# Separate signals for the running sums of ln|a| and of the angle, and a new order of the first twenty attention turns

### What is the reference?

```python
def _attn_ref(q, k, v, a_re, a_im):          # B, H, S, D = 4, 8, 768, 48
    mag = np.sqrt(a_re * a_re + a_im * a_im)
    scale = np.minimum(mag, 0.999) / (mag + 1e-06)
    a_re_n, a_im_n = (a_re * scale, a_im * scale)
    for t in range(S):
        new_re = ar * S_re - ai * S_im
        new_im = ar * S_im + ai * S_re
        kv = np.einsum('bhd,bhe->bhde', k[:, :, t], v[:, :, t])
        S_re, S_im = (new_re + kv, new_im)
        y[:, :, t] = np.einsum('bhd,bhde->bhe', q[:, :, t], S_re)
...
    x = _moe_ref(x=x, **moe_kwargs)          # 3072 tokens, 384 wide, 8 experts of 1024
    return _moe2_ref(x=x, **moe2_kwargs)     # 384 -> 1536 -> 384, silu(gate) * val
```

### Which lines change?

The call `cumulate` becomes two, `cumulate_ln` and `cumulate_angle`, each with its own waits and its own signal: the exponentials wait for the first alone, the fractions of a turn for the second. On PE the wait for all of GpSimd's constants becomes a wait for the two triangles, and the waits for the other constants move to where these are used. The lists of calls for the first twenty turns are put in another order on PE, DVE, ACT and SP, and slightly on POOL. The code of the loop behind them is the same, but for the two calls.

```diff
-        c_lt = sem("cumulated_in_psum")
+        c_Lt = sem("cumulated_ln_in_psum")
+        c_lt = sem("cumulated_angle_in_psum")
...
+        POOL_TRIANGLES = 4
...
             decay(3)
             pool.wait_ge(c_prod, 4)
             decay(4)
+            move_state(0)
             decay(5)
-            move_state(0)
-            move_state(1)
             pool.wait_ge(c_prod, 5)
             decay(6)
             decay(7)
             decay(8)
             pool.wait_ge(c_prod, 7)
             decay(9)
-            decay(10)
+            move_state(1)
             move_state(2)
             move_state(3)
             move_state(4)
+            decay(10)
             pool.wait_ge(c_prod, 8)
             decay(11)
...
+            def load_router():
+                sp.wait_ge(s_pc, POOL_REC)
+                for half in range(2):
+                    sp.dma_start(mix[half * HALF:half * HALF + D, :, D2:MIX],
+                                 moe_w_gate.rearrange("(j f d) e -> f d j e", f=2, d=D)[half]).then_inc(c_mix, 16)
+
+            load_a(0, 1)
             load_a(0, 0, (0,))
-            load_a(0, 1)
+            keep_turns(0, 0)
             load_qk(0, 0)
+            load_a(1, 1)
             load_a(1, 0)
-            load_a(1, 1)
+            load_v(0)
             load_qk(0, 1)
-            load_qk(0, 2)
-            keep_turns(0, 0)
-            load_qk(0, 3)
-            load_v(0)
-            load_qk(1, 0)
             load_a(2, 0)
             load_a(2, 1)
             keep_turns(0, 1)
+            load_qk(1, 0)
+            load_qk(0, 2)
+            load_router()
+            load_qk(1, 2)
+            load_qk(0, 3)
+            load_qk(1, 1)
+            load_qk(1, 3)
             spread_decay(0)
-            sp.wait_ge(s_pc, POOL_REC)
-            for half in range(2):
-                sp.dma_start(mix[half * HALF:half * HALF + D, :, D2:MIX],
-                             moe_w_gate.rearrange("(j f d) e -> f d j e", f=2, d=D)[half]).then_inc(c_mix, 16)
-            for b in range(1, B):
-                load_qk(1, b)
             load_v(1)
...
-            nc.vector.memset(psum[:, 6, :], 0.0).then_inc(c_y0, 1)
             square_re(0)
+            square_re(1)
             mag2(0)
             lowest_re(0)
+            ratio(0)
+            lowest_re(1)
+            ln_a(0)
+            mag2(1)
             highest_im(0)
-            ratio(0)
-            ln_a(0)
+            fraction(0)
             highest_im(1)
-            square_re(1)
-            lowest_re(1)
-            mag2(1)
-            fraction(0)
+            fraction(1)
+            ln_a(1)
             ratio(1)
-            fraction(1)
-            lowest_re(2)
-            ln_a(1)
-            ratio(2)
             rotate(0)
             square_re(2)
             fraction(2)
+            lowest_re(2)
+            fraction(3)
+            mag2(2)
             rotate(1)
-            mag2(2)
+            mask(0)
+            mask(1)
+            ratio(2)
+            nc.vector.memset(psum[:, 6, :], 0.0).then_inc(c_y0, 1)
+            add_carry(1)
+            add_kv(0)
+            lowest_re(3)
+            rotate(2)
+            fraction(4)
             highest_im(2)
-            fraction(3)
-            mask(0)
-            lowest_re(3)
-            mask(1)
-            add_carry(1)
-            rotate(2)
-            add_kv(0)
+            mask(2)
+            mask(3)
             ln_a(2)
             sum_logits(0)
...
                 act_e.wait_ge(c_low, k + 1)
+                if k < 2:
+                    act_e.wait_ge(c_lnre, k + 1)
...
-                act_e.wait_ge(c_lt, n + 1)
+                act_e.wait_ge(c_Lt, n + 1)
...
+                if at == 1:
+                    act_e.wait_ge(s_pc, POOL_REC)
...
             ln_exp_tables()
+            ln_re(0)
             square_im(0)
-            ln_re(0)
+            inverse_re(0)
+            square_im(1)
             ln_mag2(0)
-            inverse_re(0)
             inverse_mag(0)
             correction(0)
             trig_tables()
             angle(0)
             ln_exp_tables()
+            ln_mag2(1)
             ln_re(1)
-            square_im(1)
             decays(0)
+            inverse_mag(1)
             inverse_re(1)
-            ln_mag2(1)
-            inverse_mag(1)
+            decays(1)
             correction(1)
-            decays(1)
-            ln_re(2)
-            inverse_re(2)
             trig_tables()
-            act_e.wait_ge(s_pc, POOL_REC)
             trig(0, 0)
             angle(1)
-            angle(2)
             ln_exp_tables()
             decays(2)
+            ln_re(2)
             evacuate(0)
+            inverse_re(2)
             square_im(2)
-            decays(3)
             evacuate(1)
             ln_mag2(2)
+            decays(3)
+            trig_tables()
+            angle(2)
+            evacuate(2)
+            take_yT(0)
+            trig(0, 1)
+            evacuate(3)
+            ln_exp_tables()
             inverse_mag(2)
-            trig_tables()
-            evacuate(2)
-            trig(0, 1)
-            ln_exp_tables()
-            evacuate(3)
             correction(2)
-            take_yT(0)
-            ln_re(3)
             evacuate(4)
...
-            def cumulate(n, routed):
+            def cumulate_ln(n, routed):
                 m, b = divmod(n, B)
-                k = piece_of(n)
-                pe.wait_ge(c_L, k + 1)
+                if n == 0:
+                    pe.wait_ge(s_pc, POOL_TRIANGLES)
+                pe.wait_ge(c_L, piece_of(n) + 1)
+                after(pe, c_ex, n)
+                after(pe, c_rlc, routed)
+                nc.tensor.matmul(psum[:, 0, 0:DM], causal[:], la[:, m % 3, b], start=True, stop=True).then_inc(c_Lt, 1)
+
+            def cumulate_angle(n):
+                m, b = divmod(n, B)
+                if n == 0:
+                    pe.wait_ge(s_pc, POOL_TRIANGLES)
                 if m == 0:
-                    pe.wait_ge(c_th, k + 1)
+                    pe.wait_ge(c_th, piece_of(n) + 1)
                 else:
                     pe.wait_ge(c_car, m)
-                after(pe, c_ex, n)
-                after(pe, c_rlc, routed)
-                nc.tensor.matmul(psum[:, 0, 0:DM], causal[:], la[:, m % 3, b], start=True, stop=True)
                 after(pe, c_fr, n)
                 nc.tensor.matmul(psum[:, 1, 0:DM], cum_t[:], lb[:, m % 3, b], start=True, stop=True).then_inc(c_lt, 1)
 
@@ -1770,6 +1785,8 @@
 
             def transpose(u):
                 n, g = divmod(u, 2)
+                if u == 0:
+                    pe.wait_ge(s_pc, POOL_REC)
                 pe.wait_ge(c_prod, n + 1)
                 after(pe, c_tev, u)
                 for hh in range(HG):
@@ -1832,105 +1849,119 @@
                 nc.tensor.matmul(at, ones[:, 0:P], ahead[:, t0:t1].rearrange("p t e -> p (t e)"), start=False, stop=True
                                  ).then_inc(counted, 1)
 
-            pe.wait_ge(s_pc, POOL_REC)
-            cumulate(0, 0)
-            cumulate(1, 0)
-            cumulate(2, 0)
+            cumulate_angle(0)
+            cumulate_ln(0, 0)
+            cumulate_angle(1)
+            cumulate_ln(1, 0)
+            cumulate_ln(2, 0)
+            cumulate_angle(2)
             transpose(0)
+            cumulate_angle(3)
+            transpose(1)
             kv(0)
-            cumulate(3, 0)
-            transpose(1)
+            cumulate_ln(3, 0)
             scores(0)
+            scores(1)
+            kv(1)
             transpose(2)
-            scores(1)
             y_transposed(0)
+            y_transposed(1)
+            cumulate_angle(4)
             transpose(3)
-            kv(1)
             scores(2)
-            y_transposed(1)
             scores(3)
             transpose(4)
-            rows_and_logits(0, 4)
+            cumulate_angle(5)
             kv(2)
             kv(3)
-            cumulate(4, 1)
+            rows_and_logits(0, 4)
...
-                    cumulate(CUMULATE[u], max((u - 2) // 2, 0))
+                    cumulate_ln(CUMULATE[u], max((u - 2) // 2, 0))
+                    cumulate_angle(CUMULATE[u])
```

More of the change, by code:

```diff
@@ L1127, in _ @@
+            lowest_re(3)
+            rotate(2)
+            fraction(4)
+            highest_im(2)
+            mask(2)
+            mask(3)
             ln_a(2)
             sum_logits(0)
-            mask(2)
+            highest_im(3)
+            add_kv(1)
+            mag2(3)
             rotate(3)
[L1131 to L1134, removed]
             fraction(5)
             sum_logits(1)
-            mask(4)
             ratio(3)
             fraction(6)
-            ln_a(3)
+            mask(4)
@@ L1141, in _ @@
             mask(5)
             fraction(7)
+            add_kv(2)
+            ln_a(3)
             mask(6)
-            add_kv(2)
+            mask(7)
+            add_carry(2)
             rotate(4)
             sum_logits(2)
-            mask(7)
-            add_carry(2)
```

(215 more changed lines are left out.)

### Where does the old version spend its time?

One profiled execution on the slowest core, in us unless ns is written; L12 is line 12 of the kernel. 1 busy time (PEld: TensorE's weight loads), 2 busy tenths in 40 slices (PEclk: granted clock), 3 DMA queues, 4 the chain that ended last, 5 costly groups with the idle time before them and its releaser, 6 DMA issues.

```text
span 978.8 us, 15363 instructions
## 1 busy us (share of the span) xinstructions
PE 923.5 (94%) x6014; PEld 881.4 (90%) x6014; DVE 559.8 (57%) x960; ACT 373.0 (38%) x536; POOL 183.2 (19%) x207
## 2 busy tenths in 40 slices
PE   2799999999879999999999999999999999999996
PEld 0677978888769999999999999999999999999995
DVE  7998787755565666666644545444454544445442
ACT  7997998846443444444431111111111111111111
POOL 7246353533752111100000010100101010010101
PEclk9999999999979999999999999999999999999999
DMA  5554432120378977666601010100001010000000
GB/s 194 144 164 163 93 90 81 19 59 17 115 238 298 313 243 253 223 197 194 187 29 33 8 41 1 49 1 25 25 10 40 1 49 1 25 25 1 25 1 24
DMA packets 68661, 90.56 MB, mean 93 GB/s; under 512 B 26575, under 2 KB 55519, under 8 KB 68580
## 3 DMA queue, kind: packets, MB, share of 16 engines
q1 hardware_dynamic: 57444, 62.91, 21.4%
q0 software_dynamic: 4288, 14.18, 4.1%
q10 hardware_dynamic: 6848, 12.39, 3.7%
HBM read 69.72 MB, written 19.72 MB: 91 GB/s over the span
## 4 chain that ended last, share of the span: by engine, by line
PE 85%; ACT 6%; issue 3%; DVE 2%; POOL 2%; DMA 2%; SPq 0%; POOLq 0%; ACTq 0%; DVEq 0%
PE psum L2076 30%; PE psum L2088 15%; PE psum L2027 10%; PE psum L2040 10%; PE psum L1777 4%; PE psum L1786 4%; PE psum L1822 2%; PE psum L1767 2%; PE psum L1803 2%; PE psum L1825 2%; PE psum L1756 1%; PE psum L1758 1%; ACT L1375 1%; ACT arena L1453 1%; PE psum L1997 1%
## 5 line engine op out<-in xcount | busy, mean ns | idle before, releaser
L2076 PE MATMUL psum<-xT_parts,w_parts 128*128 128x384 f32 x1728 | 318.5, 337 | 1.8 <-issue 1.8
L2076 PEld LDWEIGHTS psum<-xT_parts,w_parts 128*128 128x128 f32 x1728 | 303.9, 188 | 2.1 <-issue 2.1
L1357 DVE TENSOR_TENSOR group_work<-group_work,psum 128x384 f32<-128x384 f32 x96 | 53.3, 555 | 235.0 <-ACT group_work L1734 235.0
L1734 ACT ACTIVATE group_work<-psum 128x384 f32<-128x384 f32 x96 | 47.1, 491 | 364.3 <-PE psum L2076 359.7
L2088 PE MATMUL psum<-w_parts,act_parts 128*128 128x384 f32 x864 | 168.0, 338 | 1.3 <-DVE act_parts L1364 1.2
L2088 PEld LDWEIGHTS psum<-w_parts,act_parts 128*128 128x128 f32 x864 | 152.4, 188 | 4.0 <-DVE act_parts L1364 4.0
L635 POOL DMA_INDIRECT out<-group_work,sorted_id x24 | 23.4, 976 | 535.6 <-ACT group_work L1741 530.7
L2027 PE MATMUL psum<-xT_parts,expert_parts 128*128 128x400 f32 x576 | 117.2, 348 | 1.9 <-DVE expert_parts L1299 1.6
L2040 PE MATMUL psum<-act_parts,expert_parts 128*128 128x400 f32 x576 | 114.8, 343 | 0.0
L2027 PEld LDWEIGHTS psum<-xT_parts,expert_parts 128*128 128x128 f32 x576 | 103.6, 188 | 2.4 <-DVE expert_parts L1299 1.7
L2040 PEld LDWEIGHTS psum<-act_parts,expert_parts 128*128 128x128 f32 x576 | 104.8, 188 | 0.2
(11 more groups left out here) (201 smaller groups left out, 1055.1 us busy)
## 6 DMA issues: line engine op xcount, KB each, us to landing
group_work<-in_w_pieces SPq DMA_DIRECT2D x64, 384.0 KB, 4.0
yT_scratch<-group_work ACTq DMA_DIRECT2D x8, 600.0 KB, 6.3
arena<-in_q_rows SPq DMA_DIRECT2D x24, 192.0 KB, 3.8
arena<-in_k_rows SPq DMA_DIRECT2D x24, 192.0 KB, 4.3
arena<-in_v_rows SPq DMA_DIRECT2D x24, 192.0 KB, 3.6
x_scratch<-x_all SPq DMA_DIRECT2D x24, 192.0 KB, 1.9
group_work<-yT_scratch SPq DMA_DIRECT2D x8, 576.0 KB, 3.8
xs_scratch<-group_work POOLq DMA_DIRECT2D x7, 576.0 KB, 5.4
```

The source lines that it names most:

```text
L1357: link(nc.vector.tensor_tensor(sig[:, w % 2, :], sig[:, w % 2, :], psum[:, w % 2, 0:GW], ALU.mult))
L2076: last = nc.tensor.matmul(psum[:, b, 0:GW], wt[:, i, k, f * P:(f + 1) * P], x_p[:, j, g % 2, k, 0:GW], start=(k == n == 0), stop=(k == KC ...
```

### How long did it take before?

| what | value |
|---|---|
| median of three runs | 978.82 us (978.59 to 982.46) |
| the profiled execution's own time, and its span | 980.54 us, 978.8 us |
| busy over the span: PE, DVE, ACT, POOL | 923.5, 559.8, 373.0, 183.2 us |
| chain that ended last: PE, ACT, DVE | 85%, 6%, 2% of the span |
| 12.90 us, 14.34 us | start of the first product of the sum of ln of a, and of the angle |
| q rows, k rows: 192 KB each, issue to landing | 3.8 us, 4.3 us (median) |

### What was predicted before the run?

The prediction took no single engine to bound the first twenty turns, and TensorE to set the pace from turn 20. Gains of 1.6 and some 1.5 us, about 3 of 978.8, gave 975.8 us, range 972.0 to 980.5.

### Faster or slower?

Run time went up by 1.3%.

The changed kernel takes 992.62 us (median of four runs, 991.46 to 992.79) against 979.18 us before on the same chip. The ratio is 1.0128, with a 95% interval of 1.0104 to 1.0152: it is slower by 1.3%, some 12 to 13 us. The profiled execution took 992.73 us, its span is 991.0 us.

What follows compares the result with a forecast made beforehand.

Steps and rivals of the forecast that it cites:

- The first rotation comes earlier, at 25.9 us instead of 27.51: Head, first turn: moved forward, the first rotation can't start before about 25.9 us, leaving 1.6 of up to 4.4 us.
- The terms given, 18.5, 0.7, 3.8 and 2.7: First rotation's earliest start: carry store at 18.5 us, q and k rows 0.7 to issue, 3.8 to land, GpSimd's products 2.7.
- The 1.6 us won at the first rotation: First turn: what is left of up to 4.4 us once the q and k rows queue behind the carry store.
- a better order saves some 1.5 us of TensorE's later waits: First twenty turns: of TensorE's waits, 3.2 us for masked scores and 2.5 us for yT, some 1.5 us may be saved.
- VectorE, nearly full, hardly gives more: First twenty turns: VectorE, almost always busy from 20 us on, hardly allows more than some 1.5 us off TensorE's later waits.
- late q and k rows of batches 1 to 3: First twenty turns: rows queue behind a and v, decays late, TensorE idles, loses clock: 983 us; slower by over 0.5%: 0.11.
- What the head loses reaches the end nearly whole: From turn 20 on: TensorE sets the pace, so the head's gain or loss reaches the end nearly whole.

### Why was the prediction wrong?

The main cause, outright: the new order of the calls (on PE, DVE and ACT, slightly on POOL) makes TensorE wait inside the first twenty turns. Its idle time between the first transpose and turn 20 rose from 6.6 to 16.7 us. With the old loads put back into the changed kernel it still took 989.4 us, 10.7 above the 978.7 of the kernel before, though its first transpose came 3.0 us earlier. The new loads cost as much in another place when they stand alone: in the old order of calls they took 993.4 us, with a first transpose 12.6 us late and no loss behind it (100.8 us from there to turn 20, 101.0 before). With both new it took 992.6. The separate signals alone cost nothing (978.2 us).

- *The first rotation comes earlier, at 25.9 us instead of 27.51.* Right in kind: it came at 26.88, held by GpSimd's product of q and k as foreseen, and the first transpose at 28.86 instead of 30.30. The sum missed a term: the half of a that is worked on first is now the last of the first loads, so ScalarE and VectorE began at 7.33 instead of 5.18 us, and the carry store went at 20.93 and not at 18.5. GpSimd's products, taken at 2.7 us, needed 2.0. (The terms given, 18.5, 0.7, 3.8 and 2.7, add up to 25.7 and not 25.9.)
- *The 1.6 us won at the first rotation count in full at the end, and a better order saves some 1.5 us of TensorE's later waits.* This is the step that failed. The sum was made at the first rotation, and it and the first transpose did come earlier; with the old loads the first transpose was even 3.0 us earlier than before (27.29), and the kernel was 10.7 us slower all the same. The later waits grew by 10.1 us instead of falling by 1.5: the order was taken to be better, but the prediction follows none of the lists past the first rotation. The head, as this document calls the first twenty turns, ends when turn 20 starts, and between lies a chain of hand-offs. Before, the chain from 69 us on ran on TensorE nearly alone, and TensorE had always something ready: it was idle for 0.08 us from 80 us to turn 20. In the new order it is idle for 6.0 us there.
- *VectorE, nearly full, hardly gives more.* It was 94% busy from 27.6 to 80 us before the change, and yet its amount of work is not the bound: with 10.8 us of its work taken from the kernel before, the time stayed at 978.5 us, and with 13.0 us taken from the changed kernel at 990.8. The Trainium skill (Perfetto Trace Analysis, Identifying the Most-Contended Engine) says to find the engine with the highest occupancy and to optimize it first; these two runs do not bear that out for this stretch.
- *On the other side, late q and k rows of batches 1 to 3 would idle TensorE and cost it its clock: 983 us.* Half right, and far too small, as was its chance of 0.11. The granted clock between the first transpose and 80 us fell from 0.90 to 0.82, and the late loads are real: alone they cost 14.7 us in the old order of calls. But there it is chunk 1 of a that came late (ScalarE waited 10.2 us for it), and in the new order of calls the loads cost only 2 to 3 us; moving the carry store alone behind the rows of batch 1 gave back 1 to 2 of them. Nor is the clock the main loss: with the old loads put back the granted clock up to turn 20 was 0.95 against 0.96 before, TensorE was busy for 102.0 us against 102.9, and turn 20 still came 8.1 us late.
- *What the head loses reaches the end nearly whole.* Right: turn 20 started 10.28 us late, and the first expert products 10.42 us late (297.33 instead of 286.91). Of the 12.2 us by which the profiled span grew, 1.8 came behind them.

How the chain looks before and after, from 69 to 135 us ("issue" is time of the chain in which an engine waited for nothing that the profile shows). Before:

```profile
by line: PE psum L1786 20.6%; PE psum L1777 20.3%; PE psum L1803 13.5%; PE psum L1822 11.1%; PE psum L1767 10.2%; PE psum L1756 7.6%; PE psum L1758 6.8%; PE psum L1825 6.6%; ACT arena L1453 1.6%; issue 1.4%; ACT arena L1458 0.9%; DVE logits
```

The changed kernel, the same stretch:

```profile
by line: issue 20.9%; DVE arena L938 10.6%; ACT arena L1463 4.7%; PE psum L1794 4.6%; ACT arena L1428 4.5%; ACT L1381 3.9%; DVE arena L944 3.7%; PE psum L1762 3.6%; ACT arena L1451 3.5%; ACT arena L1387 3.0%; PE psum L1803 2.8%; DVE guard L
```

A piece of it in order of time, start and length of what the chain spends there; the run is the changed kernel with the old loads (L1389 to L1402 logarithm and squares of chunk 3, L885 their sum, L940 the rotation of step 6, L946 the mask of turn 9, L1841 its y):

```profile
86.67 1.48 ACT arena L1389
...
90.32 1.49 ACT x_all L1402
...
91.83 0.06 DVE arena L885
...
93.51 1.82 DVE arena L940 x2
95.33 0.61 DVE arena L946
...
95.98 0.67 PE psum L1841 x4
```

TensorE waits for a mask that was ready to be made, behind a rotation, behind a sum, behind ScalarE's squares for the chunk after next. Moving this mask and the blocked work of three other places ahead gave back about 1 us (988.3 against 989.4 us): where a call was moved ahead, another that had been ahead of it became the wait, such as add_kv (VectorE adds the update to the carried state), for which TensorE then waited 4.4 us. So no single call that was tried holds most of the loss. That the rest is spread over the whole of the lists is the likeliest reading, but not shown.

Still open: which hand-offs would have to change together to get the 10.7 us back, and whether ScalarE's amount of work (115 us busy to turn 20 in all these kernels) bounds the new order; its work was not cut, though the old order got the same amount done by 131.3 us. No run put back the list of one engine alone (by a reading of the lists the engines would then wait for each other in a circle), so it is not known which engine's list costs most. The 1.8 us that the changed kernel's profiled execution lost behind the first expert products were not pursued.

### What carries over to other kernels?

Where several engines run fixed lists in order, an earlier start says nothing about the end: follow the chain to the point where one engine takes over for good, and count that engine's idle time up to there, before and after, from the same call on in both kernels. If it has none in a stretch, a reordering there has nothing to win and only waits to add. A share of busy time above 90% did not make VectorE the bound here; the cheap test is to take work away from the engine and see whether the end moves.

### What did the runs show of the hardware?

GpSimd's second product of q and k took 1.00 us in the changed kernel while VectorE was idle, and 1.71 us before, beside a product of VectorE with two inputs in the same memory, which took 1.24 instead of 0.96 us. The Trainium skill (SBUF — State Buffer, Who interferes with whom) has these two kinds of instruction contend for a port; this trace agrees.

TensorE's granted clock was 0.50, its lower level of 1.2 GHz, from 25 to 35 us of the changed kernel, after it had been idle for 3.12 us before 23.48; eight transposes took 1.94 us there and 1.04 to 1.10 us at full clock. The recorded clock doesn't tell all: before, after 7.83 us of idleness, the two products at 27.61 took 1.62 us where later ones take 0.81 to 0.91, under a recorded clock of 1.00. In TensorE's own busy time the slower clock is a small part of the loss: up to turn 20 it is busy for 104.4 us instead of 102.9.
